# Attention, softplus MLP and Sinkhorn experts on one core: sums for the first layer's and the experts' tokens moved and cut up, copies and drains placed elsewhere

## The edit

- `tokens_whole` adds high and low of the tokens in four operations, one for each of the four 128-row parts, where one operation did it, and the first of them waits until the first low part of a hidden tile has been made (`h_lo`).
- On ScalarE the copies `s1` and `p5` of unit 1 stand between the softplus steps of unit 0, and the copy `s1` of unit 4 between those of unit 3.
- On VectorE the drains of the last chunk (`drain_y`, four copies) stand behind `sum_12` and `result_21` of unit 0 instead of ahead of them; in `unit_rest` the output pieces are drained earlier, between the sums and the splits; in unit 8 `result_21` stands ahead of the second low part.
- On GpSimd the sums `xas` and the weight sums for the second weight slot move from behind the results of unit 7 and unit 6 to behind unit 7's last low part; the sums `xbs` are made in two halves, the first half ahead of unit 8's results `h22` and `h12` and the second behind them; the weight splits (`weights_lo`, `weight_sums_lo`) now stand ahead of both halves.

```diff
--- before.py
+++ after.py
@@ -725,23 +725,25 @@
 
             pairs(pool, body)
 
-            def token_sums(src, t0, n, sums, done):
+            def token_sums(src, t0, n, sums, done, parts=(0, 1)):
 
                 b11, b12 = src[:, 0:2, t0:t0 + n], src[:, 0:2, t0 + n:t0 + 2 * n]
                 b21, b22 = src[:, 2:4, t0:t0 + n], src[:, 2:4, t0 + n:t0 + 2 * n]
-                pool.tensor_tensor(sums[:, 0, :, :], b12, b11, ALU.subtract).then_inc(done, 1)
-                pool.wait_ge(done, 1)
-                pool.tensor_tensor(sums[:, 1, :, :], b22, sums[:, 0, :, :], ALU.subtract).then_inc(done, 1)
-                pool.wait_ge(done, 2)
-                pool.tensor_tensor(sums[:, 3, :, :], b21, sums[:, 1, :, :], ALU.subtract).then_inc(done, 1)
-                pool.tensor_tensor(sums[:, 2, :, :], b22, b12, ALU.subtract).then_inc(done, 1)
+                if 0 in parts:
+                    pool.tensor_tensor(sums[:, 0, :, :], b12, b11, ALU.subtract).then_inc(done, 1)
+                    pool.wait_ge(done, 1)
+                    pool.tensor_tensor(sums[:, 1, :, :], b22, sums[:, 0, :, :], ALU.subtract).then_inc(done, 1)
+                if 1 in parts:
+                    pool.wait_ge(done, 2)
+                    pool.tensor_tensor(sums[:, 3, :, :], b21, sums[:, 1, :, :], ALU.subtract).then_inc(done, 1)
+                    pool.tensor_tensor(sums[:, 2, :, :], b22, b12, ALU.subtract).then_inc(done, 1)
 
             def tokens_whole(t0, n):
 
-                flat = [x[:, :, :].rearrange("p a b -> p (a b)").rearrange("p (k t) -> p k t", k=KT)[:, :, t0:t0 + n]
-                        for x in (xh, xl)]
-                pool.tensor_tensor(x32[:, :, 0:n], flat[0].bitcast(F32), flat[1].bitcast(F32), ALU.add)\
-                    .then_inc(x32_done, 1)
+                for k in range(KT):
+                    flat = [x[:, :, :].rearrange("p a b -> p (a b)")[:, k * T + t0:k * T + t0 + n] for x in (xh, xl)]
+                    pool.tensor_tensor(x32[:, k, 0:n], flat[0].bitcast(F32), flat[1].bitcast(F32), ALU.add)\
+                        .then_inc(x32_done, 1)
 
             def weight_sums(s, i):
                 fp = 2 * s + i
@@ -785,12 +787,13 @@
 
             pool.wait_ge(o_lo, G * NP + G)
             pool.wait_ge(w1_lo, FT)
+            pool.wait_ge(h_lo, 1)
             tokens_whole(0, 2 * NA)
-            pool.wait_ge(x32_done, 1)
+            pool.wait_ge(x32_done, KT)
             token_sums(x32, 0, NA, xsa, xsa_sum)
             pool.wait_ge(xsa_sum, 4)
             tokens_whole(2 * NA, 2 * NB)
-            pool.wait_ge(x32_done, 2)
+            pool.wait_ge(x32_done, 2 * KT)
             token_sums(x32, 0, NB, xsb, xsb_sum)
             weight_sums(0, 0)
             weight_sums_lo(0, 0)
@@ -800,21 +803,25 @@
             result_12(0, 0)
             for s in range(SL):
                 for u in range(4):
-                    U = 4 * s + u
-                    if U + 1 == 4 * SL:
-                        pool.wait_ge(y_drained, Y_ALL)
-                        token_sums(y1, 2 * NA, NB, xbs, xb_sum)
+                    U, V, v = 4 * s + u, 4 * s + u + 1, (u + 1) % 4
+                    if V == 4 * SL:
+                        pool.wait_ge(e_lo, 4 * V)
+                        pool.wait_ge(y_drained, Y_FIRST)
+                        token_sums(y1, 0, NA, xas, xa_sum)
+                        weight_sums(s + 1, 1)
                     if u >= 2:
                         weights_lo(2 * s + u, u % 2)
                         weight_sums_lo(2 * s + u, u % 2)
-                    result_22(U + 1, (u + 1) % 4)
-                    result_12(U + 1, (u + 1) % 4)
-                    if U + 2 == 4 * SL:
-                        pool.wait_ge(y_drained, Y_FIRST)
-                        token_sums(y1, 0, NA, xas, xa_sum)
+                    if V == 4 * SL:
+                        pool.wait_ge(y_drained, Y_ALL)
+                        token_sums(y1, 2 * NA, NB, xbs, xb_sum, (0,))
+                    result_22(V, v)
+                    result_12(V, v)
+                    if V == 4 * SL:
+                        token_sums(y1, 2 * NA, NB, xbs, xb_sum, (1,))
                     if u == 1:
                         weight_sums(s + 1, 0)
-                    elif u == 2:
+                    elif u == 2 and V + 1 < 4 * SL:
                         weight_sums(s + 1, 1)
 
             def expert(e, last):
@@ -1112,8 +1119,10 @@
             unit_exp_ln(0, 0, "11")
             unit_exp_ln(0, 0, "22")
             unit_hi(0, 0, "11")
+            take_s1(1, 1)
             unit_exp_ln(0, 0, "12")
             unit_hi(0, 0, "22")
+            take_p5(1, 1)
             unit_exp_ln(0, 0, "21")
             unit_hi(0, 0, "12")
             unit_hi(0, 0, "21")
@@ -1140,18 +1149,22 @@
                     if u == 0 and s > 0:
                         act.wait_ge(unit_done, U)
                         weights2_hi(s, 0)
-                    take_s1(V, v)
+                    if V not in (1, 4):
+                        take_s1(V, v)
                     if u >= 2:
                         weights_hi(s + 1, u % 2, 1)
                     if u >= 2:
                         weights_hi(s + 1, u % 2, 2)
-                    take_p5(V, v)
+                    if V != 1:
+                        take_p5(V, v)
                     unit_exp_ln(V, v, "11")
                     unit_exp_ln(V, v, "22")
                     unit_hi(V, v, "11")
                     unit_exp_ln(V, v, "12")
                     unit_hi(V, v, "22")
                     unit_exp_ln(V, v, "21")
+                    if V == 3:
+                        take_s1(4, 0)
                     unit_hi(V, v, "12")
                     unit_hi(V, v, "21")
                     if u == 0:
@@ -1542,8 +1555,8 @@
 
             def unit_rest(V, v, drains):
 
-                for step in (("s", "22"), ("l", "11"), ("s", "12"), ("d",), ("l", "22"), ("d",), ("s", "21"), ("d",),
-                             ("l", "12"), ("d",), ("l", "21"), ("d",), ("d",), ("d",), ("d",)):
+                for step in (("s", "22"), ("d",), ("l", "11"), ("d",), ("s", "12"), ("d",), ("l", "22"), ("d",),
+                             ("s", "21"), ("d",), ("l", "12"), ("l", "21"), ("d",), ("d",), ("d",)):
                     if step[0] == "s":
                         unit_sum(V, v, step[1])
                     elif step[0] == "l":
@@ -1557,9 +1570,9 @@
             result_11(0, 0)
             sum_u3(0, 0)
             unit_sum(0, 0, "11")
-            drain_y(C1 - 1)
             sum_12(0, 0)
             result_21(0, 0)
+            drain_y(C1 - 1)
             unit_rest(0, 0, [])
 
             def tokens_a(x):
@@ -1598,8 +1611,8 @@
             sum_u3(4 * SL, 0)
             relu_lo(4 * SL, 0, "11")
             sum_12(4 * SL, 0)
+            result_21(4 * SL, 0)
             relu_lo(4 * SL, 0, "22")
-            result_21(4 * SL, 0)
             relu_lo(4 * SL, 0, "12")
             relu_lo(4 * SL, 0, "21")
 
```

## What the kernel has to compute

```python
x = attention(q, k, v, M_prev, z_prev, beta)       # 2 x 8 heads, 576 x 64, causal, plus a memory term
x = x.transpose(0, 2, 1, 3).reshape(1152, 512)     # the tokens of the first layer
# first layer: 512 -> 2048 -> 512, softplus
h = x @ w_in
g = np.maximum(h, 0.0) + np.log1p(np.exp(-np.abs(h)))
x = g @ w_out
# experts: 8 of 512 -> 1024 -> 512, relu, weighted by a Sinkhorn-normalised gate
P = exp(x @ w_gate - max); 8 times: P /= rows; P /= columns; P *= 1152 / 8
for e in range(8):
    out += P[:, e:e + 1] * (np.maximum(x @ w1[e], 0.0) @ w2[e])
```

## Baseline

| | |
|---|---|
| median of 3 runs | 1124.84 us (1124.45 to 1125.06) |
| profiled execution: its own time, its span | 1125.03 us, 1122.9 us |
| TensorE (PE) busy | 1095.2 us, 98% |
| VectorE (DVE) busy | 806.5 us, 72% |
| ScalarE (ACT) busy | 496.3 us, 44% |
| GpSimd (POOL) busy | 512.2 us, 46% |
| share of TensorE in the chain that ended last | 88% |
| mean granted TensorE clock | 0.992 |

### Its profile

One profiled execution on the slowest core, in us unless ns is written; L12 is line 12 of the kernel. 1 busy time (PEld: TensorE's weight loads), 2 busy tenths in 40 slices (PEclk: granted clock), 3 DMA queues, 4 the chain that ended last, 5 costly groups with the idle time before them and its releaser, 6 DMA issues.

```text
span 1122.9 us, 19933 instructions
## 1 busy us (share of the span) xinstructions
PE 1095.2 (98%) x6752; PEld 996.0 (89%) x6752; DVE 806.5 (72%) x1402; ACT 496.3 (44%) x1127; POOL 512.2 (46%) x540
## 2 busy tenths in 40 slices
PE   7999989999998999999999999999999999999999
PEld 5888989998886888899898998989989899898997
DVE  7999694546677687866768667686676866768664
ACT  5998655657674333443333233332333323333231
POOL 7999681124456242443524435254352542525420
PEclk8999999999999999999999999999999999999999
DMA  5443001012111010201102011021111111011002
GB/s 118 103 108 94 15 1 57 1 45 65 33 48 35 23 57 20 70 25 57 52 24 62 32 56 47 28 57 36 56 37 38 56 37 56 32 43 57 20 2 84
DMA packets 67706, 52.94 MB, mean 47 GB/s; under 512 B 32576, under 2 KB 56384, under 8 KB 67648
## 3 DMA queue, kind: packets, MB, share of 16 engines
q1 hardware_dynamic: 66448, 51.93, 15.6%
q10 hardware_dynamic: 1200, 0.27, 0.1%
HBM read 49.83 MB, written 2.36 MB: 46 GB/s over the span
## 4 chain that ended last, share of the span: by engine, by line
PE 88%; DVE 5%; POOL 2%; issue 2%; ACT 2%; SPq 1%; DMA 0%; DVEq 0%; POOLq 0%; ACTq 0%
PE ps_y L1798 36%; PE ps_h L1798 28%; PE ps_g L1798 14%; PE ps_o L1798 4%; PE ps_p L1843 2%; PE ps_s L1817 2%; DVE hl L1258 1%; DVE w2l L1258 1%; DVE acc L1653 0%; PE ps_s L1798 0%; DVE acc L1519 0%; POOL w1c_l L762 0%; POOL h L769 0%; POOL w1c_l L779 0%; ACT h_work L1073 0%
## 5 line engine op out<-in xcount | busy, mean ns | idle before, releaser
L769 POOL TENSOR_TENSOR h<-u,p 128x256 f32<-128x256 f32 (+1 forms) x72 | 64.0, 888 | 451.5 <-DVE u L1459 451.4
L1482 DVE SCALAR_TENSOR_TENSOR zl<-h,zh 128x256 fp32r<-128x256 f32 (+1 forms) x256 | 201.6, 805 | 9.7 <-ACT zh L1056 9.7
L1798 PE MATMUL ps_y<-w2c_h,zh 128*128 128x512 f32 x512 | 199.9, 390 | 0.0
L1798 PE MATMUL ps_y<-w2c_l,zh 128*128 128x512 f32 x512 | 199.2, 389 | 0.0
L1798 PE MATMUL ps_y<-w2c_h,zl 128*128 128x512 f32 x512 | 198.9, 388 | 0.0
L1056 ACT ACTIVATE zh<-h 128x256 fp32r<-128x256 f32 (+1 forms) x256 | 107.0, 441 | 137.8 <-POOL h L769 62.0
L858 ACT ACTIVATE s<-ps_h 128x256 f32<-128x256 f32 (+1 forms) x72 | 29.4, 408 | 291.8 <-PE ps_h L1798 291.8
L762 POOL TENSOR_TENSOR w1c_l<-ws,w1c_h 128x1024 fp32r<-128x1024 f32 x36 | 105.3, 2925 | 55.8 <-ACT w1c_h L858 55.8
L1798 PEld LDWEIGHTS ps_y<-w2c_h,zl 128*128 128x128 f32 x512 | 96.1, 188 | 20.1
L1798 PEld LDWEIGHTS ps_y<-w2c_h,zh 128*128 128x128 f32 x512 | 96.2, 188 | 19.0
L1798 PEld LDWEIGHTS ps_y<-w2c_l,zh 128*128 128x128 f32 x512 | 96.2, 188 | 18.5
(11 more groups left out here) (330 smaller groups left out, 3057.4 us busy)
## 6 DMA issues: line engine op xcount, KB each, us to landing
rc<-in_moe_w_dram SPq DMA_DIRECT2D x64, 512.0 KB, 3.5
q_nat<-in_q_dram SPq DMA_DIRECT2D x16, 128.0 KB, 2.6
v_nat<-in_v_dram SPq DMA_DIRECT2D x16, 128.0 KB, 2.4
raw<-in_moe_w_in_dram SPq DMA_DIRECT2D x8, 256.0 KB, 3.1
raw<-in_moe_w_out_dram SPq DMA_DIRECT2D x8, 256.0 KB, 3.2
rc<-in_moe_w_in_dram SPq DMA_DIRECT2D x4, 512.0 KB, 5.4
rc<-in_moe_w_out_dram SPq DMA_DIRECT2D x4, 512.0 KB, 4.4
out_dram<-acc SPq DMA_DIRECT2D x8, 256.0 KB, 2.0
```

Source lines behind the costliest of these rows:

```text
L769: pool.tensor_tensor(h22[:, 0:n], u3[:, 0:n], p5[:, 0:n], ALU.add).then_inc(h22_done, 1)
L1482: dve.scalar_tensor_tensor(out=z_place(u, quarter, 1), in0=rows[:, 0:n], scalar=0.0, in1=z_place(u, quarter, 0).bitcast(F32), op0=ALU.max, ...
L1798: last = pe.matmul(dst, a[x], b[y], start=start and i == 0, stop=stop and i == 2)
```

## Expected

TensorE was taken as busy nearly throughout, so only its waits and the slow clock behind them could be won. Terms 5.9 + 4.2 + 2.8 - 2.3 = 10.6 us gave 1114.2 us, range 1110.0 to 1118.5 us.

## Measured

Change in run time: -0.48%.

| | before | after |
|---|---|---|
| median of 5 runs each | 1125.06 us (1124.45 to 1125.98) | 1119.89 us (1119.83 to 1120.02) |
| profiled execution: own time, span | 1125.03 us, 1122.9 us | 1120.02 us, 1116.1 us |
| mean granted TensorE clock | 0.992 | 0.995 |

The ratio is 0.9952, with a 95% interval of 0.9938 to 0.9967: the change makes the kernel 0.5% faster, about 5.2 us, where 10.6 us were forecast. A second timing against 13 runs of the kernel before gave 0.9945 (0.9928 to 0.9961).

The account below looks back on a forecast made before the run.

Parts of the forecast that it names:

- The token additions: At 141 us, GpSimd's addition, started after the first low part and cut in four, wins 5.9 us, 1.5 us of it clock.
- The first layer's end: Units' drains up to the gate products: earlier drains win about 4.3 us, gate products wait about 1.5 us; net 2.8 us.
- the earlier drains: In the units' rest: they take most of the 3.3 us of waits for `acc` and some slow clock, about 4.3 us.
- Unit 8: Token sums and weight splits done ahead of `h22` cut the 3.8 us `h21` wait to 0.8; with clock 4.2 us won.
- Unit 0 and 1: Unit 1's 2.1 us `s1` wait goes, but P7 waits for `u2`: 1.3 us later plus 1 us clock, a 2.3 us loss.

## Looking back

### Why the prediction was wrong

The forecast was 1114.2 us, 10.6 us less than before; measured were 1119.9 us, 5.2 us less (6.2 us in a second timing). One part by itself gives the whole measured gain: with the addition of the tokens' high and low parts changed alone (cut in four, and started behind the first low part of a hidden tile) the kernel took 1119.6 us. The other parts cancel, because one of them, the weight sums moved behind unit 7, costs 3.5 us: with these sums put back alone, the kernel took 1115.65 us.

- **The token additions: right.** The prediction gave them 5.9 us; TensorE's timeline has 6.6 us by unit 0. In the kernel before, VectorE's 128x512 subtraction took 4.52 us beside GpSimd's 128x2048 addition, and the low part that TensorE needs stood behind it. It is the cut that wins: alone it gave 1120.3 us, and the later start alone 1125.0 us against 1126.1 us before, since the whole additions of 4.6 and 6.0 us then held the next operations of VectorE. The GPSIMD Engine Reference of the Trainium skill says in its section "Specifications" that GpSimd's SBUF interfaces are shared with VectorE, with contention for VectorE instructions that have two SBUF inputs; by that page, it is the subtraction's kind of input that counts, and the traces agree: such a 128x512 subtraction takes 1.67 us beside GpSimd in the changed kernel, and 0.69 us where GpSimd is idle, while a drain, with one input in PSUM, takes 0.48 us either way.

- **The first layer's end: the step that failed.** The prediction said that the earlier drains would win 4.3 us, and that the gate products would then wait about 1.5 us, for a net of 2.8 us. TensorE did reach the gate products 4.0 us further ahead than it had left unit 0 (lead 9.15 against 5.14 us). But from there to unit 8 it lost 4.7 us, and 6.3 us in a second trace. The chain: the weight sums now come on GpSimd behind the token sums, and these only behind unit 7's last low part; ScalarE waits 7.8 us to copy the weight sums' high part, the high parts of the token sums stand behind that copy in its program, VectorE waits 4.0 us for these with four drains to do, and TensorE waits 2.4 and 0.7 us for the drains. The clock then fell (granted clock 0.72 from 345 to 350 us): the eight matmuls behind the first wait took 4.06 us instead of 2.75, 1.3 us more. 2.4 + 0.7 + 1.3 = 4.4 us; the last 0.3 us are lost because the three groups no longer overlap at their ends. The prediction had named the chain, but sized it at a third: it had half of the wait and no term for the clock behind it. With the weight sums put back, 1.3 of the 4.7 us are left. They come from GpSimd's weight splits, which now stand beside VectorE's subtractions for the token sums and make one of them take 2.43 us instead of 0.67: the hold that the token additions had, at another place.

- **What the earlier drains are worth was too high as well, and the 4.0 us near the forecast 4.3 are luck.** Put back to the old order in the best of the versions built of the change's parts (1114.15 us), they cost 0.5 us of time, 1.1 us of span, and 0.6 us in the two traces, where the clock did not differ. Some 2.8 of the 4.0 us came with the token sums being made later, a move that the prediction had booked as a loss: from unit 6's first output product to the gate products it takes 18.6 us with the sums early and 15.8 us with them late, both with the old order of the drains. Of the two waits for a drain, 3.3 us together, 2.6 us were left with the old order once the token sums came later, and with the new order TensorE waits 1.3 us for the unit's last low part instead.

- **Unit 8: gain of 2.3 us, not 4.2, and the long wait went by another move than the one named.** The prediction put the 3.8 us wait for `h21` down to GpSimd's late `h22`. With GpSimd's order as before and only VectorE's order changed (`h21` ahead of the second low part), `h22` came 2 us after TensorE had gone on, and the wait was 0.9 us. `h22` was late, but it held `h21` only through VectorE's program order. VectorE's order alone shortens unit 8 by 0.8 us. GpSimd's new order brings 1.5 us more there and costs the 1.3 us at the gate products that were left above. What is missing from the 4.2 us are new waits: 1.1 us in unit 9 and 0.7 us in unit 8 for `u2`, behind splits of VectorE that GpSimd's sums hold (two low parts took 3.2 us instead of 0.4 us each). Of the 1.2 us of slow clock counted here, some 0.9 us were there: without its waits, unit 8 took 12.5 us before and 11.6 us after.

- **Unit 0 and 1: the loss was right in size, 2.1 us against 2.3.** TensorE's wait of 2.1 us for `s1` became one of 3.1 us for `u2`, as the prediction said. The rest of the 2.1 us is clock, and this part isn't the change's for certain: with the same waits the old order took 17.6 us up to the first output product in five traces and 19.1 us in four, the new one always 19.3 to 19.7. With both moves undone the kernel was 1.6 us faster, with overlapping intervals, and with `u2` taken in time between unit 0's splits two waits of 0.7 us stood in place of the 3.1 us.

- **The sum.** By the timelines: 0.7 + 6.6 - 2.1 + 4.0 - 4.7 + 2.3 = 6.8 us of span, of which the first 0.7 us is from the kernel's start and not the change's. Forecast: 5.9 - 2.3 + 2.8 + 4.2 = 10.6 us. The first layer's end (2.8 forecast, 4.0 - 4.7 = -0.7 measured) makes 3.5 us of the difference, unit 8 another 1.9 us, and the token additions give 0.7 us back. With the weight sums and unit 0's order put back, the parts that are left take 1114.15 us; that this is the forecast time is chance, as it is another kernel and its terms are other ones. With the weight sums put back, `u2` early and the token sums for the experts' second part in one piece, it took 1113.04 us, the lowest time of all versions.

### What to carry to other kernels

Where an engine takes its work in program order, follow a moved operation to everything that stands behind its consumers: the weight sums weren't needed before unit 9, 17 us after they were made, but a copy of them stood ahead of copies that were needed at once. Before moving elementwise work to GpSimd or along it, look what VectorE does at that time (both its subtractions of 4.52 us and of 2.43 us stood beside such work), and cut long GpSimd operations, so that VectorE is held for a piece and not for the whole. A wait on an engine that follows another's result may be only that engine's order: reorder the consumer before speeding up the producer.

### What the runs showed of the hardware that was not expected

- VectorE's operation with two SBUF inputs is held until GpSimd's operation beside it ends: 4.52 us beside one of 4.59 us, 6.03 us beside one of 6.00 us, each ending 0.4 to 0.6 us after it, and 1.22 us where it began within a quarter of about 1.6 us; alone it takes 0.69 us (128x512) or 0.55 us (128x384). The four quarters together take GpSimd longer than the one piece, 6.4 instead of 4.6 us; how much of that is VectorE's turns between them and how much the start of each piece, no run separates.
- The granted clock doesn't follow the length of the waits alone. With the same two waits, 0.79 and 2.13 us, 4.5 us apart, it was 1.00 behind them in some traces and 0.78 and 0.88 (in two windows of 5 us) in others, 1.5 us of time. For all that these runs show, such a wait's price in clock is a matter of chance, and versions that differ by 1.5 us can differ by that alone. The Trainium skill's page "TensorE: Matmul & The Clock Gate" gives two levels of the clock, 1.2 and 2.4 GHz, in its section "What's actually happening"; the traces agree, since behind the 3.6 us wait matmuls of 384 columns follow each other every 0.32 us and a little later every 0.17 us.
- The measured time of a run lies 2 to 5 us above its span, and the difference varies within one kernel by up to 3 us (1117.24 us with a span of 1115.1 us, 1119.99 us with 1114.9 us, in the version with unit 0's copies put back). For differences below 2 us the spans, and better still the same stretch in two traces, tell more than the times.
